# VectorE's order in a slice with transposed y: both parts of x at the head

**Profile.** One profiled execution on the slowest core, in us unless ns is written; L12 is line 12 of the kernel. 1 busy time (PEld: TensorE's weight loads), 2 busy tenths in 40 slices (PEclk: granted clock), 3 DMA queues, 4 the chain that ended last, 5 costly groups with the idle time before them and its releaser, 6 DMA issues.

```text
span 1017.5 us, 13587 instructions
## 1 busy us (share of the span) xinstructions
PE 970.7 (95%) x4634; PEld 778.4 (77%) x4634; DVE 563.2 (55%) x1062; ACT 495.7 (49%) x717; POOL 169.0 (17%) x136
## 2 busy tenths in 40 slices
PE   6889999999999999999999999999999999999998
PEld 5667777777777777776777778888888888888887
DVE  7947667666756766666555657433434334334332
ACT  2256566566555655555667786233333232332323
POOL 6634311122212211111100155000000000000000
PEclk9999999999999999999999999999999999999999
DMA  7521011111111111111102031000000000000000
GB/s 302 201 64 63 16 67 59 47 46 46 46 46 46 46 46 46 46 46 47 47 1 93 25 100 32 1 1 31 0 8 23 0 31 0 0 31 0 32 1 31
DMA packets 9534, 46.19 MB, mean 45 GB/s; under 512 B 1184, under 2 KB 1312, under 8 KB 6432
## 3 DMA queue, kind: packets, MB, share of 16 engines
q1 hardware_dynamic: 9504, 45.82, 12.5%
HBM read 41.09 MB, written 4.72 MB: 45 GB/s over the span
## 4 chain that ended last, share of the span: by engine, by line
PE 85%; DVE 8%; issue 3%; ACT 2%; DMA 1%; POOL 0%; DVEq 0%; ACTq 0%; SPq 0%; POOLq 0%
PE acc L1028 23%; PE h L1015 13%; PE h L1017 12%; PE h L1016 12%; PE acc L1032 11%; PE y_ps L997 3%; PE a_ps L969 3%; PE a_ps L973 3%; PE y_ps L992 2%; DVE g_sb L783 1%; DVE x_sb L741 1%; DVE x_sb L738 1%; DVE at_sb L752 1%; ACT L533 1%; DVE hidden L799 1%
## 5 line engine op out<-in xcount | busy, mean ns | idle before, releaser
L1028 PE MATMUL acc<-g_sb,w_sb 128*128 128x512 f32 x1152 | 302.6, 397 | 3.1 <-DVE x_sb L847 2.8
L500 ACT ACTIVATE g_sb<-hidden 128x512 fp32r<-128x512 f32 x192 | 121.3, 632 | 317.8 <-PE acc L1032 284.3
L1028 PEld LDWEIGHTS acc<-g_sb,w_sb 128*128 128x128 f32 x1152 | 209.7, 188 | 47.8 <-DVE x_sb L847 3.8
L1015 PE MATMUL h<-x_sb,w_sb 128*128 (+1 forms) x576 | 234.8, 408 | 1.7 <-DVE hidden L799 0.9
L1017 PE MATMUL h<-x_sb,w_sb 128*128 (+1 forms) x576 | 227.4, 395 | 0.0
L1016 PE MATMUL h<-x_sb,w_sb 128*128 (+1 forms) x576 | 227.3, 395 | 0.0
L783 DVE TENSOR_TENSOR g_sb<-hidden,g_sb 128x512 fp32r<-128x512 f32 x192 | 134.9, 702 | 117.3 <-ACT g_sb L500 116.8
L1032 PE MATMUL acc<-g_sb,w_sb 128*128 128x512 f32 x576 | 162.8, 390 | 0.0
L817 DVE SCALAR_TENSOR_TENSOR hidden<-h,hidden 128x512 f32<-128x512 f32 x96 | 66.4, 691 | 117.9 <-ACT hidden L549 117.7
L1017 PEld LDWEIGHTS h<-x_sb,w_sb 128*128 128x128 f32 x576 | 109.7, 191 | 24.1
L1015 PEld LDWEIGHTS h<-x_sb,w_sb 128*128 128x128 f32 x576 | 109.9, 191 | 23.1 <-POOL w_sb L407 1.3
(11 more groups left out here) (116 smaller groups left out, 883.5 us busy)
## 6 DMA issues: line engine op xcount, KB each, us to landing
ring<-loads SPq DMA_DIRECT2D x22, 1152.0 KB, 5.1
x_sb<-weights SPq DMA_DIRECT2D x16, 384.0 KB, 6.1
ring<-weights SPq DMA_DIRECT2D x16, 384.0 KB, 3.0
out<-x_sb SPq DMA_DIRECT2D x5, 768.0 KB, 3.3
hidden<-loads SPq DMA_DIRECT2D x1, 1152.0 KB, 9.1
x_sb<-loads SPq DMA_DIRECT2D x1, 1152.0 KB, 11.2
out<-ring SPq DMA_DIRECT2D x3, 256.0 KB, 2.1
u_sb<-u_rows SPq DMA_DIRECT2D x1, 192.0 KB, 2.6
```

The lines of the kernel that those rows point to most:

```text
L500: nc.scalar.activation(g_sb[:, par, 0, :], q_sb[:, par, :], ACT.Copy).then_inc(g_round, 1)
L1015: nc.tensor.matmul(h_ps[i][:, :], wt[0], xs[0], start=k == 0, stop=False)
L1028: nc.tensor.matmul(acc[c][:, :], w_sb[:, part, f, DM + c * P:DM + (c + 1) * P], g_sb[:, i, 0, :], start=f == 0 and part == 0, stop=False)
```

**Old kernel.**

| | before |
|---|---|
| time, median of 3 runs | 1019.62 us (1019.3 to 1026.39) |
| profiled execution, own time | 1019.25 us |
| its span | 1017.5 us |
| TensorE busy | 970.7 us (95%) |
| VectorE busy | 563.2 us (55%) |
| ScalarE busy | 495.7 us (49%) |
| GpSimd busy | 169.0 us (17%) |
| L783, low part of g, mean of 192 | 702 ns |
| L799, gate pass, mean of 96 | 691 ns |
| L752, mask, mean of 88 | 290 ns |
| ScalarE idle before L500, put down to L1032 | 284.3 us |

**Computes.**

```python
# B, H, S, D = 4, 8, 768, 48
for t in range(S):
    cur = einsum('bhd,bhe->bhde', u * k[t], v[t])
    y[t] = einsum('bhd,bhde->bhe', r[t], state + cur)
    state = w * state + einsum('bhd,bhe->bhde', k[t], v[t])
x = y as (3072, 384)
h = x @ w_in                       # 384 -> 2048
x = (h * tanh(softplus(h))) @ w_out    # first block
h = maximum(x @ w_in2, 0)
out = (h * h) @ w_out2             # second block
```

**Change tried.** In VectorE's `step`, the call of `rest_x` (L738, L741) moves from behind `scale_hidden` to the head of the function. `passed` is given in one slice of four, and in those `f` is odd. All operations, their waits and their counts stay the same; no other engine's program is changed.

```diff
--- before.py
+++ after.py
@@ -819,14 +819,14 @@
                                                op1=ALU.mult).then_inc(act_done, 1)
 
             def step(j, f, now=None, taken=None, passed=None, slot=None):
+                if passed:
+                    rest_x(*passed)
                 if now:
                     mask_scores(*now)
                 if slot:
                     rest_next(*slot)
                 if f % 2:
                     scale_hidden(j, f)
-                if passed:
-                    rest_x(*passed)
                 if now:
                     last = (now[0], now[1] - 1) if now[1] else (now[0] - 1, UNITS - 1)
                     if keeps_state(*last):
```

**Outcome.** New time over old: 0.9651, so faster.

The changed kernel takes 985.38 us, median of 4 runs (984.79 to 986.89), against 1019.7 us before: ratio 0.9651, 95% interval 0.961 to 0.9692 (the two medians alone give 0.9663; one of the four runs before took 1026.39 us). That is 34.3 us less. Every change of time lies in the stage that holds attention: the long wait of TensorE for the accumulators at the end of that stage (L1028, 2.07 us) comes at 563.64 us of the span before and at 530.06 us after, 33.6 us earlier, and the whole span is 33.5 us shorter (1017.5 and 984.0 us).

A forecast was written before the change was run, and what follows sets the result against it. The prediction took TensorE, busy 95% of the span, as the bound; up to 24.1 us of waits gained, less 2 us for slices behind a tile's end, gave 1019.6 - 22 = 997.5 us, range 992.5 to 1005.

The forecast's parts named there:

- What bounds the slice: First stage, slices taking up a transposed y: the state product (L992) waits for x's low part (L741), 24.1 us in 19 waits.
- When the two x operations and the masks would end: In one such slice: x operations at about 250.96, masks near 251.5, both before TensorE is ready at 252.30 us.
- The gate pass about 0.6 us later, with room behind it: Gate pass ends near 252.9 instead of 252.22, delaying arctan, sine and gates; ScalarE's rounding of g idles 284 us for TensorE.
- Sum: up to 24.1 us: Gain from removing TensorE's waits for the low part of x before the state product: at most 24.1 us.
- I take off 2 us: Slices behind a tile's end: VectorE comes late from copying accumulators, masks may end last; 2 us off the gain.
- The way to no gain: Delayed masks (1.2 us) or activation chain (0.6 us) release TensorE last: 20 slices lose some 1.5 us, about 1024; slower 0.02.

**Why the prediction had the cause and missed the size.**

The main cause of the measured outcome: before the change TensorE stood in 20 slices, before its state product (L992) or once before an up product (L1015), until VectorE had taken x out of the PSUM bank, and with both parts of x at the head it does not stand there at all. The counted waits went from 24.8 to 0 us. With two costs that hung on those waits, 5.0 us for restarting TensorE's stream 20 times and 4.8 us for three stretches at half of the full clock, that is 34.6 us; the span of the profiled execution fell by 33.5 us, the median by 34.3 us (1019.7 to 985.38).

The prediction said 997.5 us with a range of 992.5 to 1005; 985.38 lies 7 us below the range. Step by step:

- **What bounds the slice**, the low part of x ahead of the state product, in 19 waits: right (a twentieth wait for it, 0.7 us before an up product, was left out). Putting x one step later instead, behind the state update, made the waits 10 us longer and the kernel 23.4 us slower. Putting it ahead of the gate pass alone left 9.1 us of waits and gave 18.7 us.
- **When the two x operations and the masks would end**: about right. It said that x would be ready "over a second" before TensorE needs it; its own times, 250.96 and 252.30 us, give 1.34 us, and it was 1.27 us in the slice read. The masks end 0.88 us before the state product (238.79 and 239.67).
- **The gate pass about 0.6 us later, with room behind it**: right. From the transposes' start to the gate pass's end it was 3.29 us before and is 3.74 after, 0.45 us more, and the sine starts later by the same 0.45 us. No wait of TensorE for it appeared.
- **"Sum: up to 24.1 us"**: this step failed. It took the counted waits as the ceiling of the gain, and a wait cost TensorE more than its count, in two ways. First the restart: the matmuls around a wait don't overlap, 0.25 us each time (1.46 us lost for 1.22 counted, 0.67 for 0.41, 2.95 - 0.90 = 2.05 for 1.79), 5 us for 20 waits. Second the clock: the kernel before ran three stretches of 3.41 us at 1.2 GHz, each starting within 1 us behind a long wait (2.45, 1.62 and 1.42 us) and each costing 1.6 us, 4.8 us in all. The profile before shows neither as waiting. They stand in its mean clock of 0.995 and in TensorE's busy time, which the prediction left as it was: it fell from 970.7 to 961.3 us with the same matmuls.
- **"I take off 2 us" for late masks at a tile's start**: too much. The masks do end late there, but in the slice read (a tile's start at 263 us) 0.05 us before the products that need them (L997) start, 0.1 us later behind L992 than in other slices, and no slice that the change touches has a new wait for a mask.
- **The way to no gain**, masks or activation chain now releasing TensorE last and about 1024 us: did not come. Neither the masks nor the activation chain release TensorE last in any slice that the change touches.

That the slow stretches follow the waits is shown by dose and by place. With x put behind the state update and the waits 10 us longer there were twelve stretches instead of three (mean clock 0.980), and with the waits for x left only at the tiles' starts all three stretches stood at those. Waits for something else can bring one too. When a given wait is followed by one is not settled: before the change two waits of 1.62 us had none behind them where a third had, and of four runs of the kernel with x at the head in a tile's first slice only, one had a clock of 1.0 (1006.17 us) and one 0.993 (1011.39 us). The Trainium skill, "TensorE: Matmul & The Clock Gate", section "What's actually happening", has the clock gate follow how busy TensorE has been of late; the fall from 0.995 to 0.980 with the longer waits agrees. The Trainium skill, "TensorE: Matmul & The Clock Gate", section "Terms", puts the penalty at the slow time times one half; for three stretches of 3.41 us that is an estimate of 5.1 us, where the slices here give 4.8.

With x taken directly behind the mask instead of ahead of it, x was also in time (0.6 us of waits left), and the kernel took 990.13 us: so 29.5 of the 34.3 us don't need the head itself. Of the 4.6 us between the two profiled spans, two stretches at half clock make 3.2, at waits that the changed kernel has too, and small waits 1.2; why the stretches came there is open.

One more test was left out: giving alternate batches' y two places, so that TensorE need not wait whatever VectorE's order. The free columns are in the bank of the scores, which VectorE would read while TensorE writes it. It wasn't tried.

**What to carry to other kernels.**

Where TensorE is the bound, a wait in its stream is worth more than the trace counts for it: look at the distance between the same two matmuls in a waiting and in a free slice (here 0.25 us more than the count), and look whether the granted clock falls behind it. Move an operation that releases TensorE ahead of those that only feed later slices, and check that each one pushed back still ends before it is asked for; here 0.45 us of delay to the activation chain brought no wait of TensorE. A mean clock of 0.995 is already worth a look: the slow clock was about 5 of 34 us here.

**What the runs showed of the hardware that was not expected.**

- The number of stretches at half clock grew much faster than the waits: 24.8 us of waits went with three, 34.9 us with twelve, so 10 us more of waiting cost 23.4 us of time.
- The longest wait, the 2.45 us that end at 105.08 us, is 1.2 us longer than the common ones because VectorE was late. The low part of g (L783), just ahead of the gate pass and x, took 2.01 us there instead of the usual 0.70, while GpSimd was busy from 98.81 to 102.45 us splitting weights. In the timeline before:

```profile
98.81 3.64 POOL L407 TENSOR_TENSOR w_sb<-x_sb,w_sb 128x768 fp32r<-128x768 f32 x2
...
100.98 2.01 DVE L783 TENSOR_TENSOR g_sb<-hidden,g_sb 128x512 fp32r<-128x512 f32 x1
```

The Trainium skill, "Trainium Architecture — The Big Picture", section "What this means for kernel authors", says that VectorE and GpSimd contend for a shared port pair that is locked rather than split. The operation's stretch agrees with it; no run here takes the GpSimd work away.
